# All engine loops of an attention and feed-forward kernel written out at build time

## The diff under test

Every `Fori` loop of the five engine programs becomes a Python loop that runs when the program is built, so the bodies are written out one after the other. The order of the work on each engine stays, and so do tiles, buffers and semaphores. The counts that waits compare with, the addresses and the DMA descriptors' rows become constants, and no branch, loop register or arithmetic on one is left. The helper functions stay as they are; they now get a Python integer where they got a register, so their `isinstance(..., int)` cases apply to every pass.

```diff
@@ -284,7 +284,7 @@
         loads(0)
-        with sp.Fori(1, PAIRS - 2) as i:
+        for i in range(1, PAIRS - 2):
             loads(i)
@@ -389,7 +389,7 @@
         turn(1, 1)
-        with pool.Fori(1, PAIRS // 2 - 1) as d:
+        for d in range(1, PAIRS // 2 - 1):
             for u in range(2):
@@ -526,7 +526,7 @@
         two_pairs(0, first=True)
-        with pe.Fori(1, PAIRS // 2 - 1) as d:
+        for d in range(1, PAIRS // 2 - 1):
             two_pairs(d)
@@ -611,7 +611,7 @@
         two_pairs(0, first=True)
-        with act.Fori(1, PAIRS // 2 - 1) as d:
+        for d in range(1, PAIRS // 2 - 1):
             two_pairs(d)
@@ -710,7 +710,7 @@
         two_pairs(0, first=True)
-        with dve.Fori(1, PAIRS // 2 - 1) as d:
+        for d in range(1, PAIRS // 2 - 1):
             two_pairs(d)
@@ -813,14 +813,14 @@
         load1(1, 1)
-        with sp.Fori(1, C1 // 2) as i:
+        for i in range(1, C1 // 2):
             for e in range(2):
                 load1(i * 2 + e, e)
-        with sp.Fori(0, C2) as c:
+        for c in range(0, C2):
             w1, w2, w3 = (w[:, :, bass.ds(c * P, P)] for w in gate_chunks)
             load(c * 2 + C1, 0, w1, w2)
             load(c * 2 + (C1 + 1), 1, w3, w2_out[bass.ds(c * P, P), :])
-        with sp.Fori(0, TILES1) as m:
+        for m in range(0, TILES1):
             for sub, (kept, count) in enumerate(((out_act_done, m * 2 + 1), (out_dve_done, m + 1),
@@ -958,12 +958,12 @@
         two_tiles1(0, first=True)
-        with pe.Fori(1, TILES1 // 2) as d:
+        for d in range(1, TILES1 // 2):
             two_tiles1(d)
         for f in range(C1 - LAG1, C1):
             second1(TILES1 - 1, f)
         two_tiles2(0, first=True)
-        with pe.Fori(1, TILES1 // 2) as d:
+        for d in range(1, TILES1 // 2):
             two_tiles2(d)
@@ -1032,11 +1032,11 @@
         two_tiles1(0, first=True)
-        with act.Fori(1, TILES1 // 2) as d:
+        for d in range(1, TILES1 // 2):
             two_tiles1(d)
         keep_y(TILES1 - 1)
         two_tiles2(0, first=True)
-        with act.Fori(1, TILES1 // 2) as d:
+        for d in range(1, TILES1 // 2):
             two_tiles2(d)
@@ -1122,11 +1122,11 @@
         two_tiles1(0, first=True)
-        with dve.Fori(1, TILES1 // 2) as d:
+        for d in range(1, TILES1 // 2):
             two_tiles1(d)
         keep_y(TILES1 - 1)
         two_tiles2(0, first=True)
-        with dve.Fori(1, TILES1 // 2 - 1) as d:
+        for d in range(1, TILES1 // 2 - 1):
             two_tiles2(d)
```

## What the kernel has to compute

```python
q_pool = q.reshape(B, H, S // 2, 2, D).mean(axis=3)        # B=4, H=8, S=1152, D=64
scores = 1 / sqrt(D) * q_pool @ k.transpose(0, 1, 3, 2)
scores = scores - max(scores, axis=-1)
attn = exp(scores); attn = attn / (sum(attn, axis=-1) + 1e-09)
x = (attn @ v)                                             # as [2304, 512]
h = x @ w_in                                               # d_ff = 2048
g = where(h >= 1, h, where(h <= -1, 0, (h + 1) ** 2 / 4))
x = g @ w_out
h = maximum(maximum(x @ w1, x @ w2), x @ w3)               # d_ff = 768
out = h @ w_out2
```

## Where the time went without the edit

| | before |
|---|---|
| median of 3 runs | 1314.72 us |
| profiled execution | 1312.52 us, span 1310.7 us |
| granted TensorE clock | 0.993 |
| PE / PEld busy | 96% / 92% |
| DVE / ACT / POOL busy | 58% / 50% / 26% |
| chain that ended last, by engine | PE 78%, ACT 13%, issue 5%, DVE 2% |
| instruction queues | 34 packets of 0.56 MB and 45 packets of 0.37 MB |

### Profiler output for the unedited kernel

How to read it: one execution, slowest core, us unless ns; L and a number is a source line. 1 busy time by engine, 2 the same in 40 slices (tenths; PEclk the granted TensorE clock), 3 DMA queues, 4 the chain that set the end, 5 groups by cost and what they waited for, 6 DMA issues and landing times.

```text
span 1310.7 us, 24528 instructions
## 1 busy us (share of the span) xinstructions
PE 1264.3 (96%) x7876; PEld 1209.9 (92%) x7876; DVE 763.2 (58%) x1579; ACT 659.9 (50%) x1570; POOL 335.9 (26%) x332
## 2 busy tenths in 40 slices
PE   7999899998989999998999999999999999999998
PEld 6989898897989898988999999999999999999997
DVE  5888788787878788884544444444453223222221
ACT  5899888887979888982222222222222111111111
POOL 4244344433444443257900000000083000000000
PEclk9999999999999999999999999999999999999999
DMA  3111111111111111022400000000031000000000
GB/s 118 47 56 56 55 28 54 37 54 46 54 55 54 52 30 54 20 68 83 133 17 1 1 1 1 1 1 0 0 113 48 1 25 6 20 25 1 24 24 24
DMA packets 59119, 48.65 MB, mean 37 GB/s; under 512 B 2976, under 2 KB 48032, under 8 KB 59040
## 3 DMA queue, kind: packets, MB, share of 16 engines
q1 hardware_dynamic: 59040, 47.72, 12.2%
HBM read 42.99 MB, written 4.72 MB: 36 GB/s over the span
## 4 chain that ended last, share of the span: by engine, by line
PE 78%; ACT 13%; issue 5%; DVE 2%; POOL 1%; DMA 1%; ACTq 0%; SPq 0%; DVEq 0%; POOLq 0%
PE hid L868 32%; PE acc L900 15%; PE trans L413 8%; ACT probs L558 6%; PE acc L932 6%; PE values L475 5%; PE scores L456 5%; PE scores L458 4%; ACT pT_hi L548 3%; PE trans L424 1%; ACT value_aux L582 1%; DVE qT L662 1%; ACT qT L571 1%; ACT X L578 1%; PE trans L434 1%
## 5 line engine op out<-in xcount | busy, mean ns | idle before, releaser
L626 DVE TENSOR_REDUCE neg_max_parts<-scores 128x1 f32<-128x384 f32 x432 | 232.8, 552 | 38.5 <-PE scores L458 26.0
L640 DVE TENSOR_TENSOR pT_lo<-trans,pT_hi 128x384 fp32r<-128x384 f32 x432 | 213.3, 549 | 23.3 <-issue 16.6
L548 ACT ACTIVATE pT_hi<-trans 128x384 fp32r<-128x384 f32 x432 | 191.7, 491 | 58.7 <-PE trans L413 55.1
L558 ACT ACTIVATE probs<-scores,neg_max 128x768 f32<-128x768 f32 (+1 forms) x288 | 212.0, 753 | 4.3 <-DVE neg_max L633 4.3
L456 PE MATMUL scores<-kT,qT 128*128 128x384 f32 x480 | 201.4, 420 | 7.2 <-ACT probs L558 6.3
L413 PE MATMUL trans<-ident,probs 128*128 128x128 f32 x1296 | 192.1, 276 | 9.7 <-DVE qT L662 6.5
L413 PEld LDWEIGHTS trans<-ident,probs 128*128 128x128 f32 x1296 | 159.3, 142 | 25.9 <-issue 8.5
L868 PE MATMUL hid<-qT,w_slots 128*128 128x384 f32 x936 | 171.5, 336 | 0.0
L868 PE MATMUL hid<-x_hi,w_slots 128*128 128x384 f32 x624 | 167.6, 335 | 0.0
L868 PEld LDWEIGHTS hid<-qT,w_slots 128*128 128x128 f32 x936 | 163.7, 188 | 1.0
L458 PE MATMUL scores<-kT,qT 128*128 128x384 f32 x480 | 163.4, 340 | 0.0
(11 more groups left out here) (101 smaller groups left out, 1997.5 us busy)
## 6 DMA issues: line engine op xcount, KB each, us to landing
k_raw<-in_k SPq DMA_DIRECT2D x16, 576.0 KB, 4.7
v_raw<-in_v SPq DMA_DIRECT2D x32, 288.0 KB, 2.8
q_raw<-in_q SPq DMA_DIRECT2D x32, 256.0 KB, 2.7
out<-X SPq DMA_DIRECT2D x18, 256.0 KB, 2.6
q_raw<-in_moe_w_out SPq DMA_DIRECT2D x14, 256.0 KB, 3.0
k_raw<-in_moe_w SPq DMA_DIRECT2D x12, 256.0 KB, 3.1
k_raw<-in_moe_w_in SPq DMA_DIRECT2D x8, 256.0 KB, 2.8
k_raw<-in_moe_w_out SPq DMA_DIRECT2D x8, 256.0 KB, 2.9
```

The lines of the kernel that those rows point to most:

```text
L548: act.activation(*tile_places(pT[0], src, t, g), ACT.Copy).then_inc(p_hi_done, 1)
L558: act.activation(probs[:, par, :].rearrange("p (n k) -> p n k", n=GROUPS)[:, ns[0]:ns[-1] + 1], scores[:, bank:bank + len(ns), 0:SB], ACT. ...
L626: dve.tensor_reduce(neg_max_parts[:, par, n:n + 1], scores[:, score_banks(u9)[n], 0:SB], AX_X, ALU.max, negate=True).then_inc(parts_done, 1)
L640: dve.tensor_tensor(*tile_places(pT[1], src, t, g), hi.bitcast(F32), ALU.subtract).then_inc(p_lo_done, 1)
```

## Measured

New time over old: 0.984, so faster.

With every loop written out the kernel takes 1293.49 us (median of 4 runs, 1293.26 to 1294.91), against 1314.77 us before (4 runs, 1313.18 to 1316.55): a ratio of 0.984, 95% interval 0.9823 to 0.9857, or 21.3 us by the medians. Their spans, 1293.0 and 1310.7 us, differ by 17.7 us, and the traces can account for that much.

A forecast was written before the change was run, and what follows sets the result against it. The prediction took TensorE to bound the kernel in both halves. It subtracted 17 us for five returns, with zero for register waits and feed-forward: 1314.7 - 17 = 1297.7 us, predicted as 1298 us, between 1291 and 1308 us.

The forecast's parts named there:

- A stop of VectorE at each return, TensorE waits behind it: Attention loop: VectorE sits about 3 us in "issue" at each return, 16.6 us in five; TensorE waits 14.2 us.
- The stop is the cost of the backward jump, the loaded code being lost: Attention loop's returns: VectorE's stop of about 3 us comes from the jump losing loaded code; written-out loops remove it.
- The 17 us for the five returns: Attention loop: gain taken for removing five returns, between 14.2 us by idle time and 19.5 us by pass length.
- 14.2 us of idle time: Attention loop: TensorE's wait over five returns for VectorE's pT_lo subtraction, the lower count of the gain.
- 19.5 us by the length of the passes: Attention loop: two pairs take 73.90 us with a return, 70.00 us without; 3.9 us each for five returns.
- Register waits cost TensorE nothing: Inside the attention loop: "issue" pieces of 0.2 to 0.7 us go too, but TensorE hardly pauses; nothing more counted.
- Zero in the feed-forward half: Feed-forward half: TensorE's work follows without a gap over the loops' returns, so zero gain was counted.
- The forecast way to a slower kernel, new code stopping the engines as it comes: Attention half: 14 pairs of heads each bring a 3.9 us stop for new code, giving 1350 us; slower had chance 0.05.

## Afterwards

### Why the direction was right and the gain was larger than forecast

**The main cause.** The gain is VectorE's five returns to the head of its attention loop, and nothing else. With that loop alone written out the kernel took 1293.85 us, with all loops 1293.49 us, against 1314.8 us before; with that loop alone put back it took 1317.8 us. At a return VectorE stood still for 2.8 to 3.7 us (the chain's pieces) and couldn't write pT_lo, whose subtraction frees the transposition buffer, so TensorE, the bound, stood idle for 2.4 to 3.4 us.

**"A stop of VectorE at each return, TensorE waits behind it": right.** Both waits, 16.6 us of VectorE in "issue" and 14.2 us of TensorE behind pT_lo, are gone in the trace after.

**"The stop is the cost of the backward jump, the loaded code being lost": borne out for VectorE, wrong as a rule for all engines.** With VectorE's loop kept and the DMA engines quiet, each return cost it 2.72 to 2.83 us, and the only packets that moved in the 8 us around one were three of code. The Trainium skill says so in "Runtime: NRT & Kernel Launch", section "Instruction fetch mechanics": a taken branch to code outside the small window that an engine holds makes it wait for a DMA fetch. The traces agree, with 2.8 us for it on VectorE. That the code is VectorE's own is shown by the two instruction queues of the page, q8 and q14: putting back its loop alone raised q14 from 35 to 54 packets and left q8 at 65, and one packet of q14 lies inside each stop. TensorE and ScalarE paid nothing: with TensorE's loop alone put back the kernel took 1294.3 us, with ScalarE's 1293.3 us. TensorE's loop moved 21 packets of 16 KB fewer than its written-out code and ScalarE's 7 of 8 KB fewer, so their code wasn't loaded again at each return. At its five returns TensorE went on without a gap, and ScalarE had no more than the 0.47 us that it waits there in the written-out kernel too. The same section of the Trainium skill gives TensorE room for 2048 instructions and most engines for 512. The traces agree for these two: by the section's 16 KiB for 256 instructions, 21 packets for five passes are some 1100 instructions a pass of TensorE, and 7 packets some 180 a pass of ScalarE (estimates). No run here measures how long a pass of VectorE is, so whether its code is lost because it is too long to be kept is not shown.

**The 17 us for the five returns: mis-sized; measured 21.3 us by the medians, 18.8 to 23.3 us by the interval.** Two counts stood in the prediction, 14.2 us of idle time and 19.5 us by the length of the passes, and it settled between them, giving part of the pass length to work that isn't lost. That was the failing step. The idle time misses what comes after a stop: TensorE's granted clock was 0.50 to 0.52 for a few microseconds behind three of the five stops, and 1.3 us more was lost at each of these. In the profiled executions the pairs with a return took 18.3 us more than without, so the count by passes was the right one, a little high because the passes it averaged left out the fifth return, the cheapest (2.59 us). The same count gives 24.4 us for the kernel with VectorE's loop alone put back (measured 24.3) and 14.4 us with the loads late as well (measured 13.0). The remaining 3.7 us between the profiled executions' 17.6 us and the medians' 21.3 us go with the clock: 16 further executions of the kernel before took from 1310.2 us at a mean granted clock of 0.996 to 1318.3 us at 0.989, on the whole the longer the lower the clock, and the four of the kernel after 1293.3 to 1294.9 us at 0.998 to 0.996. Which stops were followed by half clock in each is not on record without a trace.

**"Register waits cost TensorE nothing": right.** With VectorE's loop alone written out, TensorE, ScalarE, GpSimd and SyncE still worked from registers, and the kernel took 1293.85 us.

**"Zero in the feed-forward half": right**, 706.9 us before and 707.0 us after.

**The forecast way to a slower kernel, new code stopping the engines as it comes: did not happen.** Straight code ran through without one "issue" stop of TensorE or VectorE, at 1.06 + 0.28 MB of code against 0.56 + 0.37 MB before.

**The size of a stop depends on what the DMA engines carry.** With VectorE's loop put back in the written-out kernel the stops grew to 4.1 us in the mean and cost 24.3 us; with the values' and keys' loads issued 11 to 13 us later they were 2.8 us, and the kernel took 1306.5 us. The packet of code in the stop came 0.8 to 1.0 us after VectorE's last instruction with the late loads, 0.9 to 1.5 us before the change, and 1.9 to 2.5 us with VectorE's loop put back, and VectorE went on about 2 us behind it in each case. So it is the code that comes late when the DMA engines are busy with the loads.

Before the change SyncE issued the keys' load 0.1 us after the start of the last instruction of VectorE's pass (159.80 against 159.69 us, and so at all five returns); with VectorE's loop put back it did so 0.96 us ahead of it (158.35 against 159.31 us; 0.67 us at the fourth return), so more of the keys stood ahead of the code. In these traces 0.43 us of the shift is GpSimd, which ended the split of the values that SyncE waits for that much earlier, and 0.64 us is SyncE, which took 0.41 us from there to the issue in place of 1.05 us. That fits the 7.8 us by which writing out everything but the three attention loops made the kernel slower than before: as loops, SyncE and GpSimd had held the load back. SyncE's and GpSimd's loops weren't put back one by one, so what each is worth in time is not shown.

### What to carry to other kernels

Look at a loop's returns in the trace engine by engine, and write out the loop of the engine that stops and frees buffers for the one that bounds the kernel; here one line of VectorE's program had the whole gain, 21 us, and with it written out the other loops were free. Don't price it by the share of "issue" in the chain: that was 5% before, 1% with all loops written out and 4% with VectorE's alone written out, at the same time as with all. Price a stop by the length of passes with and without it, not by the idle time alone, because the bounding engine may come back at a lower clock. Where a loop must stay, keep large loads off its return.

### What the runs showed of the hardware that was not expected

- A return of VectorE stopped it for 2.72 to 2.83 us with quiet DMA engines and for 3.93 to 4.44 us with the loads of values and keys, 288 and 576 KB, issued just ahead of it (the chain's pieces in each case).
- TensorE's loop of the same number of passes returned without a gap, and loaded 21 packets of 16 KB less than its written-out form; ScalarE's loaded 7 packets of 8 KB less, while VectorE's loaded 19 more.
- The packet of code for which VectorE stood still came 0.8 to 1.0 us after its last instruction with quiet DMA engines and 1.9 to 2.5 us after it with the loads, and VectorE went on some 2 us behind the packet in either case.
- TensorE idle for 2.6 us went on at a granted clock of 0.52, and idle for 2.7 us at another return at 1.00, so the idle time alone doesn't say whether the clock falls.
